# Keeping the operand a once and contracting 40 rows in the diagonal products

**Profiler page.** How to read it: one execution, slowest core, us unless ns; L and a number is a source line. 1 busy time by engine, 2 the same in 40 slices (tenths; PEclk the granted TensorE clock), 3 DMA queues, 4 the chain that set the end, 5 groups by cost and what they waited for, 6 DMA issues and landing times. The chain is left out here.

```text
span 1709.6 us, 37877 instructions
## 1 busy us (share of the span) xinstructions
PE 1494.2 (87%) x15888; PEld 1296.8 (76%) x15888; DVE 805.4 (47%) x1395; ACT 423.2 (25%) x859; POOL 403.9 (24%) x362
## 2 busy tenths in 40 slices
PE   0278476988989998899996969999999999999998
PEld 0266355876877786697795859999999999999998
DVE  5767844956855675493411133333333333333332
ACT  0023233333323323332432221111111111111111
POOL 5122354324323332231133341201010101010000
PEclk9988677999997998998998979999999999999999
DMA  7645475057046307403101051010101010100011
GB/s 196 195 107 148 131 221 163 4 144 210 27 105 172 104 5 200 109 5 99 27 1 35 10 167 34 0 34 0 34 0 34 0 34 0 34 0 0 0 46 46
DMA packets 83483, 123.06 MB, mean 72 GB/s; under 512 B 10016, under 2 KB 61472, under 8 KB 83360
## 3 DMA queue, kind: packets, MB, share of 16 engines
q1 hardware_dynamic: 83360, 121.27, 25.5%
HBM read 83.84 MB, written 37.40 MB: 71 GB/s over the span
## 5 line engine op out<-in xcount | busy, mean ns | idle before, releaser
L1330 PE MATMUL banks<-x2t,u 128*128 x1536 | 377.4, 393 | 8.6 <-POOL u L1297 8.6
L1340 PE MATMUL banks<-u,hid 128*128 128x320 f32 x2304 | 360.6, 309 | 0.0
L1340 PEld LDWEIGHTS banks<-u,hid 128*128 128x128 f32 x2304 | 349.0, 188 | 11.2
L1330 PEld LDWEIGHTS banks<-x2t,u 128*128 128x128 f32 x1536 | 284.1, 189 | 61.5 <-issue 8.8
L1395 DVE SCALAR_TENSOR_TENSOR hid<-banks,hid 128x512 fp32r<-128x512 f32 x192 | 132.8, 692 | 413.9 <-ACT hid L1365 413.9
L1365 ACT ACTIVATE hid<-banks 128x512 fp32r<-128x512 f32 x192 | 115.0, 599 | 581.5 <-PE banks L1330 581.5
L763 PE MATMUL banks<-xt,wi 128*128 128x512 f32 x768 | 197.0, 400 | 19.8 <-issue 12.4
L772 PE MATMUL banks<-wo,hid 128*128 128x320 f32 x1152 | 183.8, 309 | 5.7 <-POOL hid L1167 5.7
L772 PEld LDWEIGHTS banks<-wo,hid 128*128 128x128 f32 x1152 | 175.3, 188 | 14.1 <-POOL hid L1167 6.4
L763 PEld LDWEIGHTS banks<-xt,wi 128*128 128x128 f32 x768 | 142.3, 191 | 47.6 <-issue 21.0
L1167 POOL TENSOR_TENSOR hid<-gap,hid 128x512 fp32r<-128x512 f32 x96 | 123.7, 1288 | 223.5 <-ACT hid L903 223.2
(11 more groups left out here) (105 smaller groups left out, 1635.9 us busy)
## 6 DMA issues: line engine op xcount, KB each, us to landing
scaled_operands<-made SPq DMA_DIRECT2D x42, 520.8 KB
made<-kbaw SPq DMA_DIRECT2D x42, 520.0 KB
kb<-scaled_operands SPq DMA_DIRECT2D x24, 416.0 KB
raw<-w SPq DMA_DIRECT2D x8, 640.0 KB, 5.7
lam<-scaled_operands SPq DMA_DIRECT2D x24, 209.6 KB
raw<-w SPq DMA_DIRECT2D x8, 512.0 KB, 4.0
rt<-rvt SPq DMA_DIRECT2D x96, 40.0 KB
vt<-rvt SPq DMA_DIRECT2D x96, 40.0 KB
```

The source lines that it names most:

```text
L1330: mm = pe.matmul(p_up[f][:], u1[:, par, w, f * 128:(f + 1) * 128], xt[:, x, cols], start=(i == 0), stop=(i == 7))
L1340: mm = pe.matmul(p_dn[t][:, 0:D], hid[:, f, h, t * 128:(t + 1) * 128], u2[:, par, w, f, :], start=(f == 0 and i == 0), stop=(f == NFU - 1 ...
```

**Starting point.**

- Time, median of 3 runs: 1708.87 us (1700.08 to 1709.82)
- Profiled execution: its own time / its span: 1711.34 us / 1709.6 us
- PE matmul busy: 1494.2 us, 87%
- DVE (VectorE) busy: 805.4 us, 47%
- ACT (ScalarE) busy: 423.2 us, 25%
- POOL (GpSimd) busy: 403.9 us, 24%
- Mean granted TensorE clock: 0.942
- DMA: 123.06 MB in 83483 packets, mean 72 GB/s
- Start of the first matmuls of a diagonal / of the first inversion: 15.19 us / 61.42 us

**Task.**

```python
for t in range(S):                      # per head, D = 40
    y[t] = r[t] @ state
    Sa = state @ a[t]
    state = state * w[t] - outer(Sa, b[t]) + outer(v[t], k[t])
x = y as (3072 tokens, 320)
h = x @ w_in;  x = (h - tanh(h)) @ w_out            # 320 -> 2048 -> 320
out = sum over e of p[:, e] * (relu(x @ w1[e]) @ w2[e])    # 4 experts, 1024 wide
```

**Patch.** In the ring a unit's a is kept once, 2C columns in place of 4C. Three transfers in place of one fill a slot: w, k and b for all 104 rows, then a for rows 0 to 63 from the first of the two layouts in `kbaw`, and a for rows 64 to 103 from the second. GpSimd scales a in one operation on 104 partitions instead of two on 40 with a drain between them. The diagonal products read rows 0 to 39 or 64 to 103 of both operands instead of all 104. The scaled a is stored once, and `at` is loaded with one transfer instead of two.

```diff
--- before.py
+++ after.py
@@ -101,7 +101,7 @@
 
 
 
-OP_AZ, OP_LAM = 4 * C, 8 * C
+OP_A, OP_LAM = 4 * C, 6 * C
 OPW = OP_LAM + 2 * (C + 1)
 WW = 2 * C
 MADE = WW + OPW
@@ -153,7 +153,7 @@
         gap = sb("gap", [128, 2, TOK])
 
         made = sb("made", [128, MADES, MADE])
-        spare = sb("spare", [128, 2, MADE])
+        spare = sb("spare", [128, 2, 3 * TOK])
         xraw = spare[:, 0, 0:3 * TOK].rearrange("p (k t) -> p k t", k=3)
         x2s = spare[:, 1, 0:BATCH * D].rearrange("p (b d) -> p b d", b=BATCH)
 
@@ -190,9 +190,16 @@
 
             w, op = raw_of(i)[0:PR, 0:WW], raw_of(i)[0:PR, WW:MADE]
             return (w.rearrange("p (q t) -> p q t", q=2),
-                    op[:, 0:OP_AZ].rearrange("p (a q t) -> p a q t", a=2, q=2),
-                    op[:, OP_AZ:OP_LAM].rearrange("p (s q t) -> p s q t", s=2, q=2),
+                    op[:, 0:OP_A].rearrange("p (a q t) -> p a q t", a=2, q=2),
+                    op[:, OP_A:OP_LAM].rearrange("p (q t) -> p q t", q=2),
                     op[:, OP_LAM:OPW].rearrange("p (q t) -> p q t", q=2))
+
+        def raw_parts(eng, i):
+
+            to, a = raw_of(i), WW + OP_A
+            eng.dma_start(to[0:PR, 0:a], kbaw[i, :, 0:a]).then_inc(raw_op_in[slot(i)], 16)
+            eng.dma_start(to[0:HALF, a:a + 2 * C], kbaw[i, 0:HALF, a:a + 2 * C]).then_inc(raw_op_in[slot(i)], 16)
+            eng.dma_start(to[HALF:PR, a:a + 2 * C], kbaw[i, HALF:PR, a + 2 * C:a + 4 * C]).then_inc(raw_op_in[slot(i)], 16)
 
         def rows(s):
             return slice(HALF * s, HALF * s + HD)
@@ -320,10 +327,10 @@
                 if j is not None:
                     sp.wait_ge(op_stored[slot(j)], 16 * uses(j))
                     sp.wait_ge(lt_full, j + 1)
-                sp.dma_start(raw_of(i)[0:PR, 0:WW + OP_LAM], kbaw[i, :, :]).then_inc(raw_op_in[slot(i)], 16)
+                raw_parts(sp, i)
 
             def store_operands(i):
-                sp.wait_ge(scaled, 3 * (i + 1))
+                sp.wait_ge(scaled, 2 * (i + 1))
                 sp.dma_start(scratch[i, :, :], raw_of(i)[0:PR, WW:MADE]).then_inc(op_stored[slot(i)], 16)
 
             def both_units(p):
@@ -338,14 +345,13 @@
                 if p >= 2:
                     sp.wait_ge(kbn_full[1], p - 1)
                     sp.wait_ge(low_full, p - 1)
-                sp.dma_start(kb[:, p % 2, :, :, :, :].rearrange("p j a q t -> p j (a q t)"), both[:, :, 0:OP_AZ])\
+                sp.dma_start(kb[:, p % 2, :, :, :, :].rearrange("p j a q t -> p j (a q t)"), both[:, :, 0:OP_A])\
                     .then_inc(kb_in[p % 2], 16)
                 if p >= 2:
                     for j in range(2):
                         sp.wait_ge(sma_full[j], NB * (p - 2) + 1)
                 a = at[:, p % 2, :, :, :].rearrange("p j q t -> p j (q t)")
-                sp.dma_start(a[0:HALF, :, :], both[0:HALF, :, OP_AZ:OP_AZ + 2 * C]).then_inc(at_in[p % 2], 16)
-                sp.dma_start(a[HALF:PR, :, :], both[HALF:PR, :, OP_AZ + 2 * C:OP_LAM]).then_inc(at_in[p % 2], 16)
+                sp.dma_start(a, both[:, :, OP_A:OP_LAM]).then_inc(at_in[p % 2], 16)
 
             def load_decays(p):
 
@@ -499,15 +505,15 @@
 
                 _, b_made, a_made, _ = parts(i)
                 o = diagonal_bank(i)
-                pe.wait_ge(scaled, 3 * (i + 1))
+                pe.wait_ge(scaled, 2 * (i + 1))
                 if i >= FIRST:
                     pe.wait_ge(lt_saved, i)
                 elif i >= 2:
                     pe.wait_ge(lt_saved, i - 1)
                 for b in range(NB):
                     for h, q, s in heads:
-                        mm = pe.matmul(o[block_of(h), block_of(b)], b_made[:, 1, q, block_of(b)],
-                                       a_made[:, s, q, block_of(b)], start=True, stop=True)
+                        mm = pe.matmul(o[block_of(h), block_of(b)], b_made[rows(s), 1, q, block_of(b)],
+                                       a_made[rows(s), q, block_of(b)], start=True, stop=True)
                 mm.then_inc(lt_full, 1)
 
             def right_sides(p, j):
@@ -646,7 +652,7 @@
 
                 if j == 0:
                     pe.wait_ge(kb_in[p % 2], 16 * (p // 2 + 1))
-                    pe.wait_ge(at_in[p % 2], 32 * (p // 2 + 1))
+                    pe.wait_ge(at_in[p % 2], 16 * (p // 2 + 1))
                     pe.wait_ge(r_in[p % 3], 64 * (p // 3 + 1))
                     pe.wait_ge(v_in, 64 * (p + 1))
                     if p >= 2:
@@ -930,7 +936,7 @@
 
                 w, _, _, lam_i = parts(i)
                 if q == 0:
-                    dve.wait_ge(raw_op_in[slot(i)], 16 * uses(i))
+                    dve.wait_ge(raw_op_in[slot(i)], 48 * uses(i))
                 dve.tensor_tensor_scan(lam_i[:, q, 1:C + 1], w[:, q, :], w[:, q, :], 1.0,
                                        ALU.mult, ALU.bypass).then_inc(scanned, 1)
 
@@ -1121,11 +1127,7 @@
                 pool.tensor_tensor(out=kb_i.rearrange("p a q t -> p a (q t)"), in0=kb_i.rearrange("p a q t -> p a (q t)"),
                                    in1=w.rearrange("p q t -> p (q t)").unsqueeze(1).broadcast_to([PR, 2, 2 * C]),
                                    op=ALU.mult).then_inc(scaled, 1)
-                for s in range(2):
-                    if s:
-                        pool.drain()
-                    pool.tensor_tensor(out=a_i[rows(s), s, :, :], in0=a_i[rows(s), s, :, :],
-                                       in1=lam_i[rows(s), :, 0:C], op=ALU.mult).then_inc(scaled, 1)
+                pool.tensor_tensor(out=a_i, in0=a_i, in1=lam_i[:, :, 0:C], op=ALU.mult).then_inc(scaled, 1)
                 pool.drain()
 
             def decay_state(p):
```

**Effect.** Run time stayed within half a per cent, down by 0.35%.

Over 20 runs of each, the changed kernel took 1701.2 us (median, 1692.39 to 1708.67), the kernel before 1708.65 us (1692.44 to 1718.61). The ratio is 0.9965, with a 95% interval of 0.9948 to 0.9982: a gain of 3 to 9 us, 6 by the ratio. Single runs of one kernel differ by more than that, since the granted clock of TensorE in the recurrence differs from run to run. Runs more than 1.5% above the fastest of their kernel are left out of every ratio. The profiled execution took 1699.7 us, its span is 1697.9 us.

A forecast was written before the change was run, and what follows sets the result against it. The prediction put unit preparation on the path mainly at the start, where VectorE waits for loads and score matmuls. 6 + 0.8 + 3.5, less 0.3 for issues, is 10 us: 1708.9 becomes about 1699 us, range 1688 to 1709.

The forecast's parts named there:

- within 1%: Whole kernel: time stays within 1% of before, chance 0.74, against 0.22 for faster and 0.04 for slower by over 1%.
- Waits for the first loads, 6 us: Start: VectorE's three waits for loads of `kbaw` fall from 10.5 us to about 4.5, a gain of 6 us.
- One GpSimd operation in the chain to the scores, 0.8 us: Start: the second scaling, 0.68 us and 0.16 us before it, leaves the chain to the scores once, gaining 0.8 us.
- Both together at the start, 6.8 us: Start: the shorter load waits, 6 us, and the saved GpSimd scaling, 0.8 us, taken together.
- In the later pairs GpSimd and TensorE have slack at these places.: Later pairs: GpSimd and TensorE have slack where units are prepared; the sum has no term for their work there.
- Later stages, 3.5 us from shorter DMA queues: Later pairs: shorter queues give back 3 to 4 us of VectorE's six waits, 21.0 us in all; 3.5 in the sum.
- Diagonal products, 0 to 1 us: Diagonal matmuls on TensorE, 25.6 us over 1344 records: fewer contracted rows bring nothing, or at most 1 us.
- Extra issues, 0.3 us: SyncE: two more issues per load cost some 0.7 us each time, mostly hidden; 0.3 us taken off the gain.
- The way to a slower kernel, 1714 us, through a granted clock that falls earlier: Split transfers no faster, r and v loads delayed, denser start lowers clock earlier: about 1714 us; no chance of its own.

**Why the prediction held in its number, and where its reasons did not.**

The forecast was 1699 us with 1688 to 1709, and "within 1%" as the likeliest; measured were 1701.2 us and a ratio of 0.9965, about 6 us gained where 10 were forecast. That the sum came near is in part luck: the start gave less than it was forecast to give, the later stages gave about the amount forecast, but not for the reason forecast.

The main cause of the gain is that the units are prepared in less time, above all the ten ahead of the first inversion on VectorE. It started 4.9 us earlier, at 56.53 us instead of 61.42. Fewer bytes and the GpSimd operation that was saved for each unit, with its drain, both have a part in it. With the bytes put back the inversion started 2.4 us later than with the change, and with the second operation put back as well another 0.97 us later.

For the whole time the two parts are less certain. By the ratios, the kernel with two operations stood at 0.9987 (few bytes) and 1.0002 (all bytes) of the time before, with one operation at 0.9965 and 0.9950: the operation is worth 6.3 us, plus or minus 4.6, and the bytes 0 plus or minus 4.6. These kernels were granted different clocks, though. With the times taken to one granted clock, by a line through time against clock over 141 runs, the whole change gains 8.5 us (plus or minus 1.5), the bytes 2.6 and the operation 2.1 (each plus or minus 1.6). So neither part can be called the larger. Some 3.3 us (plus or minus 2.0) stay where bytes and scalings are as before, and no run shows what they come from; the loads in several transfers and the scaled a loaded with one transfer for a pair are what that kernel still had of the change, beside the products on 40 rows, which alone gained nothing.

- **Waits for the first loads, 6 us.** Mis-sized. The idea was right that a fifth less in the queue lets the loads land sooner: with the bytes put back the first inversion started 2.4 us later. But the three waits of VectorE fell from 10.46 to 6.64 us, 3.8 and not 6, with 0.5 us more at the first load. A fifth off every load was read as more than half off the waits for them. The loads stand behind reloads of scaled k and b and loads of r and v, whose size did not change, and they were split in three; undivided, the inversion came another 1.9 us sooner. These are sizes of single traces; two kernels with the same start differed by 1.2 us.
- **One GpSimd operation in the chain to the scores, 0.8 us.** Right: the wait for the score matmuls fell from 5.58 to 4.74 us, and returned to 5.57 us with the operation put back.
- **Both together at the start, 6.8 us.** Measured 4.9 us. The lead went down to 1.2 us in between and was 4.9 us again at the first MLP, at 289 us.
- **"In the later pairs GpSimd and TensorE have slack at these places."** This step failed for GpSimd, and for TensorE no run put it to the test: its work for these products stayed the same, 25.6 us and 24.5 us. GpSimd was busy 24% of the time, and between 90 and 830 us its scalings ended one wait of TensorE's weight loads, of 0.3 us. That looks like slack, and the sum put nothing for it. But with two more GpSimd operations in each of the 38 later units, some 1.5 us of its time a unit, the kernel took 1.0010 of the time before (0.9982 to 1.0037) in place of 0.9965. At one granted clock that is 7.0 us (plus or minus 2.1) above the change, of which this trace had lost about 1 us at the start, where the code is the same.
- **Later stages, 3.5 us from shorter DMA queues.** The amount is near: at one granted clock the change gains 8.5 us, of which the start is 4.9. The reason is shown in a small part at most. VectorE's later waits for loads did fall, from 21.0 to 15.6 us, but with all bytes put back they were still below those of before, 19.6 us. At one clock that kernel took 4.0 us more than the change (plus or minus 2.1), and 2.4 us of that is the start; by the ratio, 0.995, it lost nothing. GpSimd's shorter work beside the pairs, which the sum put at nothing, has a part; how large it is, these runs don't separate.
- **Diagonal products, 0 to 1 us.** Right. On 40 rows alone the kernel took 1.0017 (0.9983 to 1.0051) of the time before, and 32 records took 0.65 us instead of 0.66. The Trainium skill (TensorEngine Tiling (Array Packing), "Gotcha 1: PSUM Pressure") says that row tiles can't use the same PSUM bank at one time; here both halves write one bank, and the unchanged 0.65 us agrees, though no run gave them two banks.
- **Extra issues, 0.3 us.** Too low at the start if the 1.9 us of the undivided load is taken at its word. In the whole time, at one granted clock, the undivided load made no difference (0.3 us less, plus or minus 2.1).
- **The way to a slower kernel, 1714 us, through a granted clock that falls earlier.** In the two traces something like it is seen: from 100 to 150 us the changed kernel was granted 0.73 and the kernel before 0.80, and the lead shrank from 5.0 to 1.8 us between 103 and 149 us. Over all runs it comes to little: the mean granted clock was 0.9428 with the change and 0.9436 and 0.9438 before, which is about 1 us.

How the GpSimd work reaches the end is shown in part. VectorE's scans get longer when it grows: the 84 scans from the ring took 38.3 to 39.4 us in the three kernels with one scaling, 42.7 to 46.8 us in the four with two, 48.2 us with the added work. The Trainium skill (SBUF — State Buffer, "Who interferes with whom") states that a VectorE instruction with two SBUF inputs contends with a GpSimd instruction that reads SBUF, and calls the pair of ports that they share an exclusive lock. The trace agrees: two scans took 0.74 us with GpSimd idle and 1.76 us where a scaling began 0.02 us behind the first of them, and that scaling took 1.47 us where their mean is 1.28. SyncE's queue also waited longer for the scalings: 45.4 to 59.6 us between 90 and 830 us with one scaling, 64.9 to 86.8 with two, 92.1 with the added work. How the gain divides between these two ways, and whether either lies on the path at every pair, was not told apart. Nor was the change tried with the bytes alone removed from the later units.

**What to carry to other kernels.**

A small busy share does not make an engine's work free: look for what it holds up, the other engine's instructions that get longer beside it and the queue that waits for it. To test it, add to the work that is said to have slack and see whether the time moves. When removed bytes have a wait to shorten, ask what else stands in that queue, and what the smaller transfers that they need cost. When an effect is as small as the scatter from the granted clock, record the clock of every run and compare at one clock: here that changed which part of the change seemed to pay.

**What the runs showed of the hardware.**

- A scan of 104x128 fp32 on VectorE takes 0.36 us at the least and 0.41 us in the median of the changed kernel, and up to 1.43 us there beside a GpSimd scaling (1.26 us); the reciprocal, which has one input, stayed at 1745 ns in every kernel.
- Matmuls of 40 rows on alternating halves of the array, into one bank, follow each other no faster than matmuls of 104 rows: 0.65 us for 32 records.
- At one and the same work, with TensorE over 90% busy, one execution was granted 0.50 of the clock for 10 us and the other 1.00. The lead between the two traces grew by 7 us there, more than the change gains by the ratio.
- Over 141 runs of eight kernels, 0.001 less of the mean granted clock goes with 1.07 us more time (plus or minus 0.12), of some 1705.
